# Three copies of sine products to the key blocks, issued by ScalarE instead of GpSimd

## Chip, cores and metric

One core of one Trainium2 chip. The metric is the device time of the whole kernel in microseconds (us); lower is better.

## What is computed

An attention-like recurrence with a complex decay, and then two mixture-of-experts layers. Only the first is touched by the change:

```python
for t in range(S):                       # S = 768, B = 4, H = 8, D = 48
    new_re = ar * S_re - ai * S_im       # decay of step t, normalised to magnitude < 0.999
    new_im = ar * S_im + ai * S_re
    S_re, S_im = new_re + kv, new_im     # kv: outer product of k[t] and v[t]
    y[t] = q[t] @ S_re
```

The result, as 3072 rows of 384, goes through a layer of 8 experts with fixed capacity (384 rows each) and through a second, gated one.

## The kernel before

**Chunks.** The 768 steps are cut into NC = 6 chunks of 128. Within a chunk the recurrence is a masked product of queries and keys, once both are multiplied by a running decay (`ep`, its inverse `en`) and by the cosine `cs` and sine `sn` of a running angle. These products are made with the 48 channels of several heads packed on 128 partitions, in two halves: half 0 holds batches 0 and 1, half 1 batches 2 and 3. For each half of a chunk, VectorE (DVE) makes four products (L1181), counted by the semaphore `products`: number a = 0 is the query with the cosine, 1 the query with the sine, 2 the key with the cosine, 3 the key with the sine.

**Packing.** TensorE needs each pair of heads on partitions 0 to 95: cosine part on 0 to 47, sine part on 48 to 95. DMA copies inside the on-chip memory take the products there. `blocks_of(n, g, a)` lists the copies of product a of half g in chunk n: 6 for a query product, 5 for a key product. The five of a key product are, in this order, a block of 32 partitions of all four end pairs (64 KB), then for each of the two heads of a pair one of 48 partitions (144 KB) and one of 16 partitions (16 KB). SyncE's DMA queue (SP) issues the cosine products (L254), counted by `packed0` and `packed1` for the halves. GpSimd (POOL) issues the sine products (L380, in `pack_sines`, order: half 0 a = 1, a = 3, half 1 a = 1, a = 3), counted by `sines_packed0` and `sines_packed1`. Each landed copy adds 16, so that 11 copies make 176 for a half of a chunk on either semaphore. ScalarE already issues five copies of this kind once, in chunk 0.

**Steps.** There are STEPS = 24 steps s, one for each chunk and batch. TensorE runs, for each, `scores(s)` (L827: queries against keys; 16 matmuls), `outer(s)` (L839), `rows(s)` (L854 and L860) and, one step late, `turn_x(s-1)` (L871). `scores(s)` first waits for `packed` and `sines_packed` of its half. In the last step of a chunk the order is outer, rows, scores of the next chunk's first batch, turn_x. The last chunk's steps, 20 to 23, have no outer product. Of it, `scores(20)` and `scores(21)` need half 0, `scores(22)` and `scores(23)` half 1.

**ScalarE's order.** In each step ScalarE copies keys out of PSUM (`take_keys`, L582, twice), then the finished rows (`take_rows(s-1)`, L590), then the turned rows (`take_x(s-2)`, L598), and issues the store of those (`store_x(s-2)`, L605). Between them it takes units of the next chunk's functions (`fill`). By step 19, the last of chunk 4, none of these are left.

After step 23 comes a search (which rows go to which expert, mostly DVE with short matmuls), and from then on TensorE multiplies by the expert weights until the end. GpSimd fills constant tables after its last packing copy and signals `tables`, for which the search waits.

Of the kernel before, what the change touches and what calls it, by code (L numbers as in the profile page):

```python
# [37 lines left out]
def build(nc, q, k, v, a_re, a_im, split, ends, w11, w12, sk2, g2, w21, w22, out, B, H, S, D):  # L38
    P = 128
    NC = S // P  # L40
# [37 lines left out]
    with ctx:  # L78
        ev = Events(nc, ctx)
# [117 lines left out]
        def by_tile(t, g):  # L197
            return half(t, g).rearrange("p (j t) -> p j t", t=P)

        def pair(b, i):  # L200

            g, one = divmod(b, 2)
            return 6 * g + 2 * i + one if i < 3 else TILES + 2 * g + one

        STEPS = B * NC
        PACKS, SINES = 16 * 11, 16 * 11

        def blocks_of(n, g, a):

            src, dst, width, row, step = ((ep, queries, QW, 0, P + SD), (qn, queries, QW, D, P + SD),  # L210
                                          (en, keys, KW, 0, P), (kn, keys, KW, D, P))[a]
            to, tiles = dst[n % 2].rearrange("p (j w) -> p j w", w=width), by_tile(src, g)
            six, two = slice(6 * g, 6 * g + 6), slice(TILES + 2 * g, TILES + 2 * g + 2)
            thirty_two = tiles[SD:P, 0:4, :]
            blocks = []
            if step == P:
                blocks.append((to[row:row + 32, two, :].rearrange("p j (e t) -> p (j e) t", e=2), thirty_two))
            for e in range(2):
                cols = slice(e * step, e * step + P)
                if step != P:  # L220
                    blocks.append((to[row:row + 32, two, cols], thirty_two[:, e:4:2, :]))
                blocks.append((to[row:row + D, six, cols], tiles[e * D:(e + 1) * D, :, :]))
                blocks.append((to[row + 32:row + D, two, cols], tiles[SD + 16 * e:SD + 16 * e + 16, 4:6, :]))
            return blocks
# [123 lines left out]
        def _(pool):  # L348
# [25 lines left out]
            def pack_sines(n, g, a):  # L374

                if n >= 2:
                    pool.wait_ge(ev("rows_ready"), B * (n - 1))
                pool.wait_ge(ev("products"), 4 * (2 * n + g) + a + 1)
                for dst, src in blocks_of(n, g, a):
                    pool.dma_start(dst, src).then_inc(ev(f"sines_packed{g}"), 16)  # L380

            for n in range(NC):
                if n + 1 < NC:
                    for g in range(2):
                        magnitude(n + 1, g)
                for g in range(2):
                    for a in (1, 3):
                        pack_sines(n, g, a)
                if n + 1 < NC:
                    for g in range(2):  # L390
                        log_steps(n + 1, g)
# [91 lines left out]
        def _(act):  # L483
# [92 lines left out]
            def take_keys(s, j):  # L576

                act.wait_ge(ev("masked"), 2 * s + j + 1)
                if s >= 1:
                    act.wait_ge(ev("outer_ready"), s)  # L580
                two = psum[:, 2 * j:2 * j + 2, P:P + 320].rearrange("p i (e w) -> p i e w", w=160)
                act.copy(keys_nat[:, j * 2 * KD:(j + 1) * 2 * KD].rearrange("p (i e w) -> p i e w", i=2, e=2),  # L582
                         two[:, :, :, 0:SD]).then_inc(ev("keys_turned"), 1)

            def take_rows(s):

                act.wait_ge(ev("rows_ready"), s + 1)
                if s >= 2:
                    act.wait_ge(ev("x_ready"), s - 1)
                act.copy(xT1[s % 2], bank[5 + s % 2]).then_inc(ev("rows_taken"), 1)  # L590

            def take_x(s):

                act.wait_ge(ev("x_ready"), s + 1)
                if s >= 2:
                    act.wait_ge(ev("logits_taken"), s - 1)
                    act.wait_ge(ev(f"rows_stored{s % 2}"), 16 * (s // 2))
                act.copy(x_rows[s % 2][:, :], bank[7][:, 0:(H // 2) * XW]).then_inc(ev("x_taken"), 1)  # L598

            def store_x(s):  # L600

                c, b = s // B, s % B
                n = b * NC + c
                act.wait_ge(ev("x_taken"), s + 1)
                act.dma_start(rows1[n * P:(n + 1) * P, :].rearrange("p (i w) -> p i w", w=SD),  # L605
                              x_rows[s % 2][:, :].rearrange("p (i w) -> p i w", w=XW)[:, :, 0:SD])\
                   .then_inc(ev(f"rows_stored{s % 2}"), 16)
# [28 lines left out]
            def fill(units):  # L636
                for _ in range(units):
                    next(stream, None)

            for s in range(STEPS):  # L640
                first, second, third, fourth = ((2, 0, 0, 0), (2, 3, 5, 0), (0, 2, 2, 2), (0, 2, 4, 0))[s % B]
                if s < STEPS - B:
                    fill(first)
                    take_keys(s, 0)
                    take_keys(s, 1)
                    fill(second)
                if s >= 1:
                    take_rows(s - 1)
                if s >= 2:
                    take_x(s - 2)  # L650
                if s < STEPS - B:
                    fill(third)
                if s >= 2:
                    store_x(s - 2)
                if s < STEPS - B:
                    fill(fourth)
# [124 lines left out]
            with act.Fori(0, n_pairs) as i:  # L781
                for p in (1, 0):
                    n = 2 * i + FIRST + 1 - p
# [4 lines left out]
        def _(pe):  # L788
            pe.wait_ge(ev("constants"), 1)

            def end_decays(c):

                if c == 0:
                    pe.wait_ge(ev("splits_in"), 32)
                pe.wait_ge(ev("at_end"), 2 * (c + 1))
                to = bank[0][0:SD, 2 * P - 32:2 * P].rearrange("p (h b) -> p h b", b=B)
                by_pair = to.rearrange("p (i e) b -> p i e b", e=2)

                def pick(m):
                    return ends_sb[:, m * SD:(m + 1) * SD]  # L800

                for e in range(2):
                    pe.matmul(by_pair[:, 0:3, e, :], pick(e), at_end.rearrange("p (i b) -> p i b", b=B), start=True, stop=True)  # L803
                for e in range(2):
                    pe.matmul(to[:, H - 2 + e, :].rearrange("p (g i) -> p g i", g=2), pick(2),
                              at_end[:, 0:2 * B].rearrange("p (i g e) -> p g i e", i=2, g=2)[:, :, :, e],
                              start=True, stop=False)
                    pe.matmul(to[:, H - 2 + e, :], pick(3 + e), at_end[:, 2 * B:3 * B], start=False, stop=True)

            def scores(s):  # L810
                c, b = s // B, s % B
                p, last = c % 2, c == NC - 1
                if s == 0:
                    pe.wait_ge(ev("units_set"), 2)
                pe.wait_ge(ev(f"packed{b // 2}"), PACKS * (c + 1))
                pe.wait_ge(ev(f"sines_packed{b // 2}"), SINES * (c + 1))
                for i in range(H // 2):
                    if i % 2 == 0 and s >= 1:
                        pe.wait_ge(ev("masked"), 2 * (s - 1) + i // 2 + 1)
                        pe.wait_ge(ev("keys_turned"), min(2 * (s - 1) + i // 2 + 1, 2 * (STEPS - B)))  # L820
                    if i == 0 and b == 0 and not last:
                        end_decays(c)
                    j = pair(b, i)
                    for e in range(2):
                        q0 = j * QW + (0, P + SD)[e]
                        from_, to, width = (q0, (0, 3 * P)[e], P) if last else (q0 - (0, SD)[e], (0, 288)[e], P + SD)
                        mm = pe.matmul(bank[i][:, to:to + width], keys[p][0:SD, j * KW + e * P:j * KW + (e + 1) * P],  # L827
                                       queries[p][0:SD, from_:from_ + width], start=True, stop=True)
                    if i % 2 == 1:
                        mm.then_inc(ev("scores"), 1)  # L830
# [34 lines left out]
            def turn_x(s):  # L865
# [7 lines left out]
                mm.then_inc(ev("x_ready"), 1)  # L873

            scores(0)
            for s in range(STEPS):
                if s % B < B - 1:
                    scores(s + 1)
                if s < STEPS - B:
                    outer(s)  # L880
                rows(s)
                if s % B == B - 1 and s + 1 < STEPS:
                    scores(s + 1)
                if s >= 1:
                    turn_x(s - 1)
# [798 lines left out]
```

## Time and profile before

| What | us |
|---|---|
| median of 3 runs | 870.0 |
| lowest and highest of them | 863.57, 870.48 |
| the profiled execution | 862.52 |
| its span, first to last instruction | 860.8 |
| TensorE busy in the span | 734.9 (85%) |
| DVE busy | 464.4 (54%) |
| ScalarE busy | 323.3 (38%) |
| GpSimd busy | 225.8 (26%) |

Times within the profiled execution are counted from the start of its span. The last chunk's packing lies at 235 to 256 us, the end of the attention part at about 276 us. The profile infers what released a wait from semaphore events; where it finds nothing, it writes "issue".

### The profile page before, as it was taken

Reading aid. Unit: us, or ns where it says so; the run is one execution under the profiler, and the core shown is the slowest. Engines: PE = TensorE matmul, PEld = TensorE weight load, DVE = VectorE, ACT = ScalarE, POOL = GpSimd, SP = SyncE. Lnnn points to the kernel's source line nnn. Section 1 sums busy time; section 2 is a strip of 40 time slices with the busy share of each in tenths; the row PEclk is TensorE's granted clock in tenths of the full one; section 3 lists DMA queues with packets and bytes.
Section 4 is the critical chain, followed back from the end, with each engine's and each line's share of the span. In section 5 each row is a group of like instructions: output and inputs, shape, how many; then the busy total and the mean of one; then the engine's idle time right before and its main releaser. Section 6 shows DMA issues by size and latency. Waiting matters only on the chain.

```text
span 860.8 us, 15002 instructions
## 1 busy us (share of the span) xinstructions
PE 734.9 (85%) x5481; PEld 549.4 (64%) x5481; DVE 464.4 (54%) x1212; ACT 323.3 (38%) x591; POOL 225.8 (26%) x285
## 2 busy tenths in 40 slices
PE   0067798789877329999999999999999999999997
PEld 0066787788876225666566656556656877788775
DVE  5989999989963573738373747474203500000000
ACT  8889898969712001121111111122121222222221
POOL 0464574655172010110102020202362210000000
PEclk9998999968989558999999999999999999999999
DMA  7193857656361040414141313145432999999991
GB/s 273 49 310 86 287 141 249 169 211 172 135 175 56 2 175 1 161 43 156 46 147 56 147 56 147 32 169 183 150 133 92 345 387 342 323 319 315 320 325 49
DMA packets 92828, 149.24 MB, mean 173 GB/s; under 512 B 21781, under 2 KB 70289, under 8 KB 92000
## 3 DMA queue, kind: packets, MB, share of 16 engines
q1 hardware_dynamic: 65584, 116.12, 39.2%
q0 software_dynamic: 11456, 24.03, 9.1%
q10 hardware_dynamic: 15728, 8.29, 3.3%
q8 instruction: 37, 0.61, 0.3%
q14 instruction: 23, 0.19, 0.1%
HBM read 112.58 MB, written 19.93 MB: 154 GB/s over the span
## 4 chain that ended last, share of the span: by engine, by line
PE 65%; DVE 23%; issue 5%; DMA 3%; ACT 2%; POOL 1%; SPq 1%; DVEq 0%; ACTq 0%; POOLq 0%
PE bank L941 16%; PE bank L954 15%; PE bank L1055 9%; PE bank L1064 9%; PE bank L893 5%; DVE arena L1181 3%; PE bank L827 2%; DVE arena L1141 2%; DVE arena L1212 2%; PE bank L978 2%; DVE arena L1156 2%; DVE arena L1228 2%; DMA arena<-sorted 2%; PE bank L930 1%; DVE arena L1147 1%
## 5 line engine op out<-in xcount | busy, mean ns | idle before, releaser
L941 PE MATMUL bank<-arena 128*128 128x384 f32 x384 | 143.9, 510 | 2.9 <-issue 2.8
L954 PE MATMUL bank<-arena 128*128 128x384 f32 x384 | 138.7, 496 | 0.0
L827 PE MATMUL bank<-arena 96*128 96x224 f32 (+1 forms) x384 | 89.5, 397 | 25.6 <-ACT arena L582 16.4
L827 PEld LDWEIGHTS bank<-arena 96*128 96x128 f32 x384 | 79.6, 227 | 29.9 <-issue 27.4
L1055 PEld LDWEIGHTS bank<-arena 128*128 128x128 f32 x816 | 94.1, 192 | 5.0 <-ACT arena L734 0.5
L1055 PE MATMUL bank<-arena 128*128 128x128 f32 x816 | 94.7, 275 | 0.3 <-ACT arena L734 0.3
L1064 PE MATMUL bank<-arena 128*128 128x384 f32 x272 | 93.4, 486 | 0.0
L941 PEld LDWEIGHTS bank<-arena 128*128 128x128 f32 x384 | 67.5, 191 | 36.8 <-issue 4.2
L1613 DVE SCALAR_TENSOR_TENSOR arena<-bank,arena 128x384 f32<-128x384 f32 x17 | 10.5, 617 | 149.0 <-PE bank L1064 149.0
L954 PEld LDWEIGHTS bank<-arena 128*128 128x128 f32 x384 | 67.9, 190 | 34.6
L380 POOL DMA_DIRECT2D arena<-arena x132 | 73.3, 568 | 51.6 <-DVE arena L1181 48.9
L446 POOL DMA_INDIRECT arena<-rows,arena x24 | 24.8, 1035 | 219.0 <-DVE arena L1401 213.8
L676 ACT ACTIVATE arena<-bank 128x384 f32<-128x384 f32 x64 | 31.4, 490 | 131.6 <-PE bank L941 131.6
L734 ACT ACTIVATE arena<-bank 128x128 f32<-128x128 f32 x136 | 35.7, 277 | 82.6 <-PE bank L1055 82.6
L1064 PEld LDWEIGHTS bank<-arena 128*128 128x128 f32 x272 | 49.1, 190 | 27.0
L893 PEld LDWEIGHTS bank<-arena 128*15 128x15 bf16 x1344 | 36.4, 88 | 40.6 <-DVE arena L1417 34.0
L468 POOL DMA_INDIRECT out<-arena x17 | 16.7, 982 | 159.6 <-DVEq L1617 139.5
L893 PE MATMUL bank<-arena 128*15 128x8 bf16 x1344 | 42.1, 166 | 18.0 <-DVE arena L1417 17.9
L803 PE MATMUL bank<-arena,ends_sb 128*96 128x12 f32 x20 | 2.8, 253 | 55.1 <-DMA arena<-arena 55.1
L365 POOL TENSOR_TENSOR arena<-arena 128x768 f32<-128x768 f32 x10 | 32.5, 3247 | 57.3 <-DVE arena L1149 57.3
L1423 DVE TENSOR_REDUCE arena<-bank 15x1 f32<-15x8 f32 x56 | 8.6, 154 | 70.1 <-PE bank L893 70.1
L669 ACT COPY arena<-bank 128x384 f32<-128x384 f32 x24 | 11.5, 478 | 92.9 <-PE bank L930 92.9
(266 smaller groups left out, 1176.7 us busy)
## 6 DMA issues: line engine op xcount, KB each, us to landing
arena<-in_moe_w SPq DMA_DIRECT2D x50, 1536.0 KB, 7.7
arena<-arena POOLq DMA_DIRECT2D x48, 144.0 KB, 3.3
arena<-arena SPq DMA_DIRECT2D x46, 144.0 KB, 3.5
arena<-in_v SPq DMA_DIRECT2D x6, 1024.0 KB, 9.6
arena<-in_a_re SPq DMA_DIRECT2D x12, 384.0 KB, 4.1
arena<-in_a_im SPq DMA_DIRECT2D x12, 384.0 KB, 5.0
arena<-in_q SPq DMA_DIRECT2D x12, 384.0 KB, 6.4
arena<-in_k SPq DMA_DIRECT2D x12, 384.0 KB, 7.0
```

The source lines that it names most:

```text
L365: pool.tensor_tensor(half(mg, g), half(mg, g), half(t1, g), ALU.add).then_inc(ev("mag2"), 1)
L380: pool.dma_start(dst, src).then_inc(ev(f"sines_packed{g}"), 16)
L446: pool.indirect_dma_start(out=xe[p][:, t * DM:(t + 1) * DM], out_offset=None, in_=rows1, in_offset=bass.IndirectOffsetOnAxis(ap=toks_i[:, ...
L676: act.activation(hT[n % 2][:, f * CAP:(f + 1) * CAP], pP[f % 2][:, 0:CAP], ACT.Relu)\
L734: act.activation(hT[p][:, f * P:(f + 1) * P], slot_hidden[f % 4][:, 0:P], ACT.Relu).then_inc(ev("relu2"), 1)
L827: mm = pe.matmul(bank[i][:, to:to + width], keys[p][0:SD, j * KW + e * P:j * KW + (e + 1) * P], queries[p][0:SD, from_:from_ + width], sta ...
L893: mm = pe.matmul(search_bank[0:TH, counts_at:counts_at + E], cmp_[:, n * TH:(n + 1) * TH], co[:, n * E:(n + 1) * E], start=(n == 0), stop= ...
L941: mm = pe.matmul(pP[f % 2][:, 0:CAP], w1_sb[p][:, kt * FF + f * P:kt * FF + (f + 1) * P], xeT[p][:, kt * CAP:(kt + 1) * CAP], start=(kt == ...
L954: mm = pe.matmul((pY, pKV)[m % 2][:, 0:DM], hT[p][:, f * CAP + t * P:f * CAP + (t + 1) * P], w2_sb[p][:, f * DM:(f + 1) * DM], start=(f == ...
L1055: mm = pe.matmul(slot_hidden[f % 4][:, 0:P], w1_sb[p][:, kt * FF + f * P:kt * FF + (f + 1) * P], xeT[p][:, kt * P:(kt + 1) * P], start=(kt ...
L1064: mm = pe.matmul((pY, pKV)[p][:, 0:DM], hT[p][:, f * P:(f + 1) * P], w2_sb[p][:, f * DM:(f + 1) * DM], start=(f == 0), stop=(f == FT - 1))
L1181: dve.tensor_tensor(half(dst, g), half(src, g), half(wave, g), ALU.mult).then_inc(ev("products"), 1)
```

## The change

In the last chunk, for half 0 and the key's sine product (a = 3), the first three of the five copies (64, 144 and 16 KB) are taken from GpSimd's list and are issued by ScalarE, in step 19 after its `take_keys` and ahead of `take_rows(18)`. ScalarE first waits for the steps of chunk 3 to have read the buffer (`rows_ready`) and for the product. The three are counted by `packed0` in place of `sines_packed0`, and the numbers that `scores` waits for are adapted.

```diff
+        SHARED = 3
+
+        def packs_by(c, g):
+            return PACKS * (c + 1) + (16 * SHARED if (c, g) == (NC - 1, 0) else 0)
+
+        def sines_by(c, g):
+            return SINES * (c + 1) - (16 * SHARED if (c, g) == (NC - 1, 0) else 0)
...
-                for dst, src in blocks_of(n, g, a):
+                shared = SHARED if (n, g, a) == (NC - 1, 0, 3) else 0
+                for dst, src in blocks_of(n, g, a)[shared:]:
                     pool.dma_start(dst, src).then_inc(ev(f"sines_packed{g}"), 16)
...
+                if s == STEPS - B - 1:
+                    act.wait_ge(ev("rows_ready"), B * (NC - 2))
+                    act.wait_ge(ev("products"), 4 * (2 * (NC - 1)) + 4)
+                    for dst, src in blocks_of(NC - 1, 0, 3)[:SHARED]:
+                        act.dma_start(dst, src).then_inc(ev("packed0"), 16)
                 if s >= 1:
                     take_rows(s - 1)
...
-                pe.wait_ge(ev(f"packed{b // 2}"), PACKS * (c + 1))
-                pe.wait_ge(ev(f"sines_packed{b // 2}"), SINES * (c + 1))
+                pe.wait_ge(ev(f"packed{b // 2}"), packs_by(c, b // 2))
+                pe.wait_ge(ev(f"sines_packed{b // 2}"), sines_by(c, b // 2))
```

## Rows read from the trace of the kernel before

**Rows 1.** Chain of waits, 242 to 256 us; columns: start us, us, what.
```profile
242.51 3.66 DMA arena<-arena
246.16 3.94 issue
250.11 3.75 PE bank L827 x16
```

**Rows 2.** Timeline, TensorE, 250 to 263 us; start, us, line, idle before.
```profile
250.11 3.75 PE L827 MATMUL bank<-arena 96*128 96x128 f32 x16 [5.25 <-issue]
253.65 1.88 PE L871 MATMUL bank<-split_sb,arena 128*128 128x104 f32 x8
255.32 2.62 PE L827 MATMUL bank<-arena 96*128 96x128 f32 x16
...
260.76 1.97 PE L827 MATMUL bank<-arena 96*128 96x128 f32 x16
```

**Rows 3.** Timeline, packing copies issued by GpSimd and by SyncE's queue, 235 to 252 us.
```profile
236.90 0.55 POOL L380 DMA_DIRECT2D arena<-arena  x1 [18.13 <-DVE arena L1181]
240.05 11.59 POOL L380 DMA_DIRECT2D arena<-arena  x21 [2.61 <-issue]
...
235.50 15.95 SPq L254 DMA_DIRECT2D arena<-arena  x22
```

**Rows 4.** DMA issues of single copies, 242 to 251 us; size, us to landing.
```profile
rows<-x_rows ACTq DMA_DIRECT2D x1, 192.0 KB, 4.4
arena<-arena SPq DMA_DIRECT2D x1, 16.0 KB, 3.7
arena<-arena POOLq DMA_DIRECT2D x1, 64.0 KB, 3.2
arena<-arena POOLq DMA_DIRECT2D x1, 144.0 KB, 3.6
arena<-arena POOLq DMA_DIRECT2D x1, 16.0 KB, 3.5
...
arena<-arena POOLq DMA_DIRECT2D x1, 16.0 KB, 4.9
...
arena<-arena SPq DMA_DIRECT2D x1, 16.0 KB, 4.8
```

**Rows 5.** Timeline, ScalarE, 240 to 246 us.
```profile
240.23 1.07 ACT L582 COPY arena<-bank 128x384 f32<-128x384 f32 x2 [4.08 <-DVE arena L1228]
241.21 0.59 ACT L590 COPY arena<-bank 128x512 f32<-128x512 f32 x1
...
242.24 0.52 ACTq L605 DMA_DIRECT2D rows<-x_rows  x1
244.90 0.58 ACT L590 COPY arena<-bank 128x512 f32<-128x512 f32 x1 [2.70 <-PE bank L860]
```

**Rows 6.** Timeline, DVE: products 2 and 3 of half 0.
```profile
237.66 1.83 DVE L1181 TENSOR_TENSOR arena<-arena 128x768 f32<-128x768 f32 x2
```

**Rows 7.** Busy by stretch: PE, PEld, DVE, ACT, POOL; then PEclk, DMA share, GB/s.
```profile
240.00:245.00 5.00, 4.60 (x58) 4.14 (x56) 4.93 (x8) 1.95 (x5) 4.95 (x9) 1.00 0.76 205
245.00:250.00 5.00, 0.00 (x0) 0.00 (x0) 2.46 (x5) 0.49 (x1) 5.00 (x10) 0.98 0.89 245
```

**Rows 8.** Timeline, TensorE: two earlier idle times, at 132 and 170 us.
```profile
135.20 3.26 PE L827 MATMUL bank<-arena 96*128 96x224 f32 x16 [2.92 <-ACT arena L582]
...
174.68 6.24 PE L827 MATMUL bank<-arena 96*128 96x224 f32 x16 [4.92 <-ACT arena L582]
```

**Rows 9.** Busy by stretch, columns as in rows 7: clock and the long last stretch.
```profile
131.00:135.00 4.00, 1.28 (x11) 1.11 (x9) 3.93 (x8) 2.93 (x6) 1.98 (x2) 1.00 1.08 288
...
174.90:188.40 13.50, 13.50 (x71) 12.43 (x70) 11.20 (x16) 7.81 (x13) 3.92 (x3) 0.50 0.68 255
...
249.93:256.70 6.77, 6.59 (x31) 6.62 (x32) 2.60 (x5) 0.51 (x1) 5.44 (x26) 0.50 0.47 125
...
328.40:860.00 531.60, 523.00 (x3505) 354.59 (x3504) 196.88 (x762) 109.75 (x300) 86.28 (x86) 1.00 0.51 180
```

## The prediction

> **What bounds the kernel now.** I read the page first. It says that TensorE is the busiest engine over the span and that GpSimd works a quarter of the time, which tells nothing of one short stretch, so I went to the place of the change: the chain of waits, and then the timeline of each engine from 235 to 262 us.
>
> TensorE stands idle for 5.25 us ahead of `scores(20)`, which starts at 250.11 [rows 2]; its work before ended at 244.86. That hole is on the chain of waits [rows 1]. What fills it is the question. The chain names a copy issued by SyncE's queue that lands at 246.16 (242.51 + 3.66), and then 3.94 us of "issue", a wait that it can't attribute. `scores(20)` has just one other wait that can be open so late: `sines_packed0`, the copies of GpSimd. They can be placed. GpSimd issues one copy at 236.90, stands 2.61 us, and issues 21 more from 240.05 in 11.59 us, 0.552 us each [rows 3]. Half 0 has eleven sine copies, so its last is the tenth of the 21: it starts at 240.05 + 9 x 0.552 = 245.02. It is a 16 KB copy, and the one issued there takes 4.9 us to land [rows 4]: 249.9, which is 0.2 us ahead of the first matmul. So the gate is the last of GpSimd's copies of half 0, some 3.8 us after SyncE's, and neither ScalarE nor TensorE.
>
> The product that the last five copies take is long there: products 2 and 3 of half 0 are made from 237.66 to 239.49 [rows 6], and GpSimd gets to the first copy of product 3 (the sixth of the 21) only at 240.05 + 5 x 0.552 = 242.81. GpSimd's queue of issues, then, sets the time, together with how long a copy takes to land.
>
> **The change part by part.**
>
> *Removed from GpSimd:* three of the five copies of product 3, at 242.81 to 244.47. The last copy of half 0 moves up by 3 x 0.552 = 1.66 us, from 245.02 to 243.36. I assume the same time to land, 4.9 us, so 248.3, and TensorE starts 0.2 us later, at 248.45. That is a gain of 1.66 us. The bounds of the landing come from [rows 4]: with the 3.5 us of the other 16 KB copy of the same product, it would land at 246.9, and the gain would be 3.1 us. At the other end the DMA engines are so loaded that a copy issued earlier lands no earlier, and the gain is 0. I take 4.9 us, since the two last copies of a half that end such a burst take 4.9 and 4.8 us [rows 4], and the same copy is still the last of its half.
>
> *Added to ScalarE:* two waits and three issues. Its key copies end at 241.30, and `take_rows(18)` begins at 241.21 [rows 5] (starts and ends overlap a little there). The product is there since 239.49 [rows 6], 1.8 us earlier, and the rows of chunk 3 are far in the past, so the waits cost nothing. One issue costs ScalarE 0.52 us by the store at 242.24 [rows 5]; three cost 1.6 us, from 241.3 to 242.9. The third starts at about 242.3. With 3.2 to 4.9 us to land [rows 4] the three are there by 245.5 to 247.2, ahead of the 248.3 of GpSimd's last. SyncE's half of `packed0` lands at 246.16 as before. So the gate stays `sines_packed0`.
>
> *Moved behind them on ScalarE:* `take_rows(18)`, `take_x(17)` and its store start 1.6 us later: 242.9 in place of 241.21, the store at 243.9 in place of 242.24. Who waits for them? `take_rows(18)` frees the bank of `rows(20)` and feeds `turn_x(18)`, both behind `scores(20)` on TensorE, at 248.45 or later. `take_x(17)` feeds a short DVE reduction that stands behind the products. ScalarE itself then waits 2.70 us for `rows(19)` ahead of its copy at 244.90 [rows 5]; the delay of 1.6 us fits into that. Price nothing; if that cover were gone, 1.6 us.
>
> *The rest of GpSimd's list:* half 1 comes up to 1.66 us earlier too, then the tables. Neither is waited for: the last copies of half 1, issued by either queue at about 251, land in 4.8 us [rows 4], at 255.6 to 256, and `scores(22)` starts at 260.76 [rows 2]. Moved up by 1.7 us it would start at 259.1, still 3 us behind them.
>
> *Is the gain kept?* From 250.11 to 276 us TensorE's work is in one chain, the search follows when the last rows are done, and from 328 us on TensorE is busy for 523.0 of 531.6 us at full clock [rows 9]. Nothing stands there that runs on its own clock and could take the 1.7 us back. The sum is -1.66 us on 862.5 us of the profiled execution, 0.2%: 860.9. The median of the three runs is 7.5 us above that execution, and the three themselves are 6.9 us apart; the same 1.7 us off the median gives 868.3.
>
> **TensorE's clock.** The idle time has a second price. The granted clock falls to its lower level (0.50, 1.2 GHz) just ahead of `scores(20)` and stays there from 249.93 to 256.70 [rows 9]. The 16 matmuls of `scores(20)` take 3.75 us, those of `scores(21)` 2.62, and the same 16 at full clock 1.97 us [rows 2]: 1.8 and 0.65 us lost, and some 0.7 us more on the 8 of `turn_x` between them (1.88 us here), 3.1 us in all. Would an idle time of 5.25 - 1.66 = 3.6 us keep the clock up? An earlier one of 2.92 us did (1.00 in the stretch 131 to 135), one of 4.92 us didn't: the 16 matmuls after it took 6.24 us where they take 3.26 [rows 8, 9]. 3.6 us lies between, nearer to the first, but no row shows one of that length. I don't count this into the sum.
>
> **The rivals.**
>
> *The DMA engines bind, and the gain is small.* The engines are busy 0.76 of 240 to 245 us and 0.89 of 245 to 250 us [rows 7]. If bytes set the time, all copies issued before the last one must go through first, whoever issues them. The free share is 0.24 x 5 = 1.2 us in the first five microseconds and 0.11 x 5 = 0.55 us in the second, and the moved copies can only fill the first: gain 0 to 1.2 us, about 0.5, so 869.5. For it: landing takes 4.9 us for 16 KB. Against it: single copies issued a little earlier land in 3.2 to 3.6 us, and whether it is 16 or 144 KB makes little difference [rows 4], so there is little queue. The Trainium skill (DMA: Bandwidth & Descriptors, "Issuing engines are not separate DMA queues") says that copies issued by these three engines interleave on the same 16 DMA engines, so that spreading the issues saves issue time alone; by that rule alone it is the 1.66 us of issue or, with full engines, this rival. No row here tells which.
>
> *The clock stays up.* The 1.66 us and the 3.1 us, 4.8 us: 865.2.
>
> *Slower: a longer stretch at the lower clock.* The resumed work meets the clock's fall at another point. After the idle time of 4.92 us the clock was low for the whole of 174.90 to 188.40, 13.5 us [rows 9], against 6.8 us after this one. If the last chunk got such a stretch, 6.7 us more of dense TensorE work would run at half speed and cost 3.4 us: +1.7 us net, 871.7. It decides once the low stretch is over 3.3 us longer than now (half of that is the 1.66 us). Against it: the matmuls here are the same dense ones that brought the clock back after 6.8 us.
>
> *The change doesn't reach the gate.* If SyncE's part of `packed0`, or ScalarE's copies in it, landed only at 250, the time would not move. The landing at 246.16 [rows 1] and 3.7 us for the last of them [rows 4] leave 3.8 us of room, so I give this little.
>
> **How the numbers follow.** Forecast (gain of 1.0 to 3.1 us, likeliest 1.7): 0.58. DMA engines bind, gain under 1.0: 0.16. Clock stays up, gain over 3.1: 0.14. Longer low clock, slower by up to 2: 0.08. Gate not reached: 0.04. All of these lie within 0.6% of the time before, and about 1% (8.7 us) is what a measurement of this kernel can tell from no change. Only the scatter between runs can carry a median past it: of the four executions shown two are near 863 and two near 870, so that a median of the lower kind would be 863.57 - 1.7 = 861.9, or 0.9% below 870.0, and with 3.1 us of gain 860.5, past 1%. Faster by over 1%: 0.07; slower by over 1%: 0.02; within: 0.91. The range takes that lower kind at its low end, 860.5, and the slower rival at its high one, 871.7.
>
> **What would show it.** After the change: GpSimd's last copy of half 0 starts 1.7 us earlier after its 21-row (now 18); three copies on ScalarE's queue at 241.3 to 242.9, in about 0.52 us each; `take_rows(18)` 1.6 us later with no one waiting; TensorE's idle time ahead of `scores(20)` 3.6 us, ended by the copy that GpSimd issues last; the 16 matmuls after it 3.75 us if the clock fell, about 2 if not. It is wrong if the landing of that last copy stretches beyond 6.6 us (then nothing is gained), if ScalarE stands at its new wait, if the three copies land after GpSimd's last, or if `scores(22)` gets an idle time ahead of it.

## The result, and the profile after

The changed kernel takes 865.05 us (median of 20 runs, 860.24 to 869.71), the kernel before 869.05 us (20 runs, 863.57 to 870.77). The measured ratio is 0.9962, with a 95% interval of 0.9946 to 0.9978: 3.3 us faster, between 1.9 and 4.7 (the medians by themselves are 4.0 us apart). The time lies in the range of the prediction and the sign is right; the likeliest gain, 1.7 us, was half of the measured one and just outside its interval. The range, 860.5 to 871.7 us, took in no change and a slower kernel too, so that the hit says little of the mechanism.

In the profiled execution the span is 860.2 us, only 0.6 us below that of before. Most of what the change gains is there at 276 us, and most of it is gone again at the end, lost after about 700 us. Each part has its lines.

Timeline of TensorE in the changed kernel (`scores` is L840 now, `turn_x` L884), to be read beside [rows 2]:

```profile
247.60 2.02 PE L840 MATMUL bank<-arena 96*128 96x128 f32 x16 [2.56 <-DMA arena<-arena]
249.46 1.04 PE L884 MATMUL bank<-split_sb,arena 128*128 128x104 f32 x8
250.33 1.97 PE L840 MATMUL bank<-arena 96*128 96x128 f32 x16
...
256.41 2.05 PE L840 MATMUL bank<-arena 96*128 96x128 f32 x16 [1.13 <-DMA arena<-arena]
```

The idle time ahead of `scores(20)` went from 5.25 to 2.56 us. The 16 matmuls take 2.02 us, not 3.75: the clock didn't fall. The granted clock, the number before the last two, is 1.00 where [rows 9] has 0.50:

```profile
247.60:256.50 8.90, 7.77 (x81) 7.31 (x81) 4.11 (x9) 1.59 (x3) 7.52 (x30) 1.00 0.76 172
```

And there is a new idle time of 1.13 us ahead of `scores(22)`.

Timelines of GpSimd, of ScalarE's queue and of SyncE's queue, beside [rows 3, 5]:

```profile
237.08 0.55 POOL L388 DMA_DIRECT2D arena<-arena  x1 [19.32 <-DVE arena L1194]
240.24 3.91 POOL L388 DMA_DIRECT2D arena<-arena  x7 [2.61 <-issue]
244.96 6.08 POOL L388 DMA_DIRECT2D arena<-arena  x11 [0.81 <-DVE arena L1194]
...
241.07 1.98 ACTq L659 DMA_DIRECT2D arena<-arena  x3
243.16 0.58 ACT L598 COPY arena<-bank 128x512 f32<-128x512 f32 x1 [1.67 <-issue]
...
235.68 16.36 SPq L261 DMA_DIRECT2D arena<-arena  x22
```

GpSimd's eight copies of half 0 are the first row and the x7 of the second; the last of them starts at 243.6. The next row has half 1, which now waits 0.81 us for its product: GpSimd is no longer behind. ScalarE's three take 1.98 us.

Single copies in the changed kernel, the last of half 0 on each of the three queues, beside [rows 4] (size, us to landing):

```profile
arena<-arena ACTq DMA_DIRECT2D x1, 16.0 KB, 4.3
arena<-arena SPq DMA_DIRECT2D x1, 16.0 KB, 4.5
arena<-arena POOLq DMA_DIRECT2D x1, 16.0 KB, 3.9
```

ScalarE's is there at about 246.7, SyncE's (issued at 242.84) at 247.3, GpSimd's at 247.5. In the kernel before it was SyncE's at 246.16 and GpSimd's at 250.0. The queues are level now: SyncE's landing took 3.7 us and takes 4.5, GpSimd's took 4.9 and takes 3.9.

The chain of waits of the changed kernel names the new wait (start, us, what):

```profile
251.43 4.93 DMA arena<-arena
256.37 0.04 issue
256.41 1.60 PE bank L840 x12
```

It is SyncE's last copy of half 1. Its 22 copies take 16.36 us to issue, 15.95 before, and the last lands at 256.4, where TensorE is now early enough to wait for it.

The search starts at 271.85 us, in the kernel before at 276.12: 4.27 us earlier, and the first of the 18 slots (the equal pieces into which the second expert layer's work is cut) follows 390.3 us later in the one and 390.4 us later in the other. From there on the traces part. A slot takes 10.85 us of TensorE's work unless it waits for its rows. TensorE's waits for those rows, the first line of the kernel before, the second of the changed one (us in total, times, longest):

```profile
PE bank L1049 <- DMA arena<-sorted: 1.0, 2, 0.7
```

```profile
PE bank L1062 <- DMA arena<-sorted: 3.7, 5, 1.3
```

From the start of the first slot to that of the last it is 2.8 us more than 17 x 10.85 in the kernel before and 6.4 us in the changed one; the part of this beyond the waits wasn't followed up. So 4.27 - 0.1 - 3.6 = 0.6 us is left in this pair of executions. Whether that is the change's doing was the first thing to test.

### The profile page after: what moved, and what is told of

Read it like the earlier page. It is cut to its first block, busy times and chain, and to the rows that moved or that the text cites. A ratio compares the mean times of both kernels' runs of the same rounds, so it can differ in the third digit from the quotient of the medians.

```text
span 860.2 us, 15003 instructions
## 1 busy us (share of the span) xinstructions
PE 735.1 (85%) x5481; PEld 547.6 (64%) x5481; DVE 464.0 (54%) x1212; ACT 322.8 (38%) x591; POOL 224.2 (26%) x282
## 4 chain that ended last, share of the span: by engine, by line
PE 62%; DVE 22%; DMA 6%; issue 4%; SPq 3%; ACT 2%; POOL 1%; ACTq 0%; DVEq 0%; POOLq 0%
PE bank L954 16%; PE bank L967 15%; PE bank L1068 8%; PE bank L1077 8%; PE bank L906 5%; DMA arena<-sorted 4%; PE bank L840 3%; SPq L261 3%; DVE arena L1169 2%; DVE arena L1194 2%; DVE arena L1154 2%; PE bank L991 2%; DVE arena L1225 2%; DMA arena<-arena 2%; DVE arena L1241 1%
## 5 line engine op out<-in xcount | busy, mean ns | idle before, releaser
L840 PE MATMUL bank<-arena 96*128 96x224 f32 (+1 forms) x384 | 92.4, 405 | 21.0 <-ACT arena L590 13.4
L840 PEld LDWEIGHTS bank<-arena 96*128 96x128 f32 x384 | 81.8, 230 | 26.1 <-issue 18.4
L1626 DVE SCALAR_TENSOR_TENSOR arena<-bank,arena 128x384 f32<-128x384 f32 x17 | 10.5, 617 | 151.4 <-PE bank L1077 151.4
L906 PEld LDWEIGHTS bank<-arena 128*15 128x15 bf16 x1344 | 36.4, 88 | 40.7 <-DVE arena L1430 33.5
```

The lines of the kernel that those rows point to most:

```text
L906: mm = pe.matmul(search_bank[0:TH, counts_at:counts_at + E], cmp_[:, n * TH:(n + 1) * TH], co[:, n * E:(n + 1) * E], start=(n == 0), stop= ...
```

## The experiments

The whole time of one and the same kernel scatters by 7 to 12 us, and most of what is tested here is worth 1 to 3. So each kernel was also read in its profile, from one common point: the start of GpSimd's first packing copy of the last chunk (T0), which none of the edits moves. Columns: from T0 to `scores(20)`; TensorE's idle time just ahead of it; the time of its 16 matmuls, about 2.0 us at full clock (2.4 GHz) and 3.75 at the lower one; from T0 to the search; and the extra time of the 18 slots. The times from T0 and the slots' extra are differences of starts in the timelines. The last column has the ratio to the kernel before of the same comparison, with its interval.

| Kernel | T0 | to scores(20) | idle | 16 matmuls | to search | slots' extra | ratio |
|---|---|---|---|---|---|---|---|
| before | 236.90 | 13.21 | 5.25 | 3.75 | 39.2 | 2.8 | |
| before_again | 239.15 | 13.17 | 5.21 | 3.75 | 38.8 | 9.2 | 1.001 (0.998 to 1.004) |
| changed | 237.08 | 10.52 | 2.56 | 2.02 | 34.8 | 6.4 | 0.996 (0.995 to 0.998) |
| after_again | 236.48 | 10.44 | 1.27 | 2.02 | 33.8 | 6.5 | 0.997 (0.994 to 1.000) |
| clock_before | 236.50 | 13.51 | 1.33 | 2.02 | 36.4 | 5.9 | 0.998 (0.995 to 1.002) |
| clock_after | 238.02 | 10.62 | 0.00 | 2.05 | 35.0 | 8.5 | 0.996 (0.993 to 1.000) |
| gone3 | 242.69 | 9.70 | 0.53 | 2.05 | 34.3 | 7.5 | 0.995 (0.992 to 0.998) |
| share1 | 241.32 | 11.50 | 2.33 | 3.75 | 37.5 | 4.7 | 0.998 (0.995 to 1.001) |
| share5 | 242.72 | 11.04 | 1.88 | 3.65 | 35.6 | 6.4 | 0.996 (0.993 to 0.999) |
| half1 | 238.52 | 10.57 | 2.61 | 2.02 | 33.5 | 6.6 | 0.997 (0.994 to 0.999) |
| half1_clock | 237.64 | 10.90 | 1.44 | 2.75 | 35.4 | 4.2 | 0.994 (0.990 to 0.997) |
| early_before | 241.29 | 12.36 | 4.40 | 3.58 | 36.9 | 3.8 | 1.000 (0.997 to 1.002) |
| early_after | 240.62 | 10.62 | 1.46 | 2.05 | 34.4 | 5.5 | 0.998 (0.995 to 1.001) |
| balanced | 240.79 | 12.15 | 2.98 | 3.75 | 37.8 | 2.9 | 0.999 (0.996 to 1.002) |

**The kernel before once more.** No edit.

> The kernel before itself, profiled once more. Times below are counted from the start of GpSimd's first packing copy of the last chunk. Two questions. (1) The gate: scores(20) should start 13.2 to 13.5 us after that copy as in the two executions seen (before, and the one with filled idle time), and the search 39.2 us after it if the clock fell again, 36.4 if not. (2) The last stretch: 18 slots from 666 us on took 2.8 us more than 17 times 10.85 us in the one profile of before, and 5.9 to 8.5 us in five profiles of other kernels. Theory S (scatter of each execution, in waits for the row copies of a slot): before shows 5 to 8 us now. Rival (the earlier start of the changed kernels is lost there): it shows about 3 us again. Ratio 1.000.

The gate repeats within 0.04 us, and the clock fell again. The slots cost 9.2 us more than 17 x 10.85 this time; its waits:

```profile
PE bank L1049 <- DMA arena<-sorted: 6.6, 6, 1.5
```

So the last stretch of one and the same kernel differs by 6.4 us between two executions. The 3.6 us that seemed lost there are scatter of this kind, not shown to be a cost of the change. T0 itself differs by 6 us over the table, for kernels that are the same up to it (but for one added copy in three of them). These two together are as large as the scatter of the whole time.

T0 goes with TensorE's clock in the chunks ahead. The granted clock over the first 235 us is 0.93 in the kernel before (T0 at 236.90) and 0.87 in share5 (T0 at 242.72): 34 and 61 us at the lower level. Over the 14 profiles T0 and this time at the lower level have a correlation of 0.87. The whole time does the same: in the 114 executions of the kernel before that were measured beside the experiments, it falls as the mean granted clock of the execution rises (correlation -0.66). So part of the scatter goes with the clock. The waits of the last stretch don't: the granted clock is 1.00 from the first slot to 860 us in before and to 868 us in before_again.

**The changed kernel once more.** No edit.

> The changed kernel once more, to see which of its two gains repeats. Theory A (issue queue): the last copy of half 0 on GpSimd's queue starts at about 243.5 us, scores(20) at 247.5 to 248.5, in each execution. Theory B (clock): half of the 4.3 us by which the attention part ended earlier came from TensorE's clock staying up in this one execution (16 matmuls of scores(20) in 2.02 us, not 3.75); it depends on where the idle time of 2.6 us falls, and the execution profiled now may have it or not. Time against before: A alone -2.5 us (ratio 0.997), A and B -4.3 us (0.995).

Both gains are there again: 10.44 us to the gate, the clock up. The new wait ahead of `scores(22)` is 0.23 us here, 1.13 in the first profile, which is the 1.0 us between 33.8 and 34.8. The ratio, 0.997, agrees with the first, but its interval reaches 1.000.

**Does the clock cost anything on the path?** TensorE gets work in its idle time: the matmuls of `outer(19)` again, three times, into a bank that nobody reads.

```diff
+            def keep_clock(times):
+                c, b = NC - 2, B - 1
+                pe.wait_ge(ev("masked"), 2 * (STEPS - B))
+                pe.wait_ge(ev("keys_turned"), 2 * (STEPS - B))
+                for _ in range(times):
+                    for h in range(H):
+                        pe.matmul(bank[3][0:SD, h * HD:(h + 1) * HD], keys_nat[:, h * SD:(h + 1) * SD],
+                                  vn[c % 2][:, (b * H + h) * HD:(b * H + h + 1) * HD], start=True, stop=True)
...
+                if s == STEPS - B - 1:
+                    keep_clock(3)
```

> The kernel before, unchanged in its copies, with 24 matmuls (three times those of the outer product of step 19, into a bank that nobody reads) put into TensorE's idle time ahead of scores(20), so that the clock has no reason to fall. Theory B (the clock is worth 3.1 us here): scores(20) still starts at about 250.1, takes 1.9 to 2.1 us, scores(22) starts 3 us earlier than before, time -3 us (ratio 0.9965). Rival (the clock costs nothing on the path, since masks and copies set the pace): scores(22) within 1 us of before, ratio 1.000. Should the filling end later than the copies land, scores(20) starts later instead.

```profile
244.39 4.29 PE L871 MATMUL bank<-arena 128*96 128x64 f32 x48
250.01 2.02 PE L827 MATMUL bank<-arena 96*128 96x128 f32 x16 [1.33 <-issue]
251.87 1.04 PE L880 MATMUL bank<-split_sb,arena 128*128 128x104 f32 x8
252.74 1.97 PE L827 MATMUL bank<-arena 96*128 96x128 f32 x16
```

Those are the added matmuls, the gate 0.3 us later than before, and then `scores(20)`, `turn_x(18)` and `scores(21)` at full clock (granted 1.00 from 249.90 to 256.70). The search starts 2.8 us earlier after T0 than in the first profile of before, and 3.1 us earlier counted from the gate (2.8 against before_again). The price of the clock, worked out as 3.1 us in the prediction, is right in size and lies on the path. The ratio, 0.998 with an interval on both sides of 1, is too coarse to confirm it. The two profiles carry it.

**The same in the changed kernel**, with `keep_clock(1)`.

> The changed kernel with 8 such matmuls (1.5 us) in the idle time of 2.6 us ahead of scores(20). Theory: where the clock already stayed up nothing is to be gained; where it fell in some executions, the mean gains. Expected against before: -4.3 us (ratio 0.995), equal to the changed kernel in its profiled execution; if the changed kernel's clock falls in most executions, 1 to 2 us better than it.

As expected for an execution whose clock stays up anyway: 35.0 us to the search, and no gain over it. The wait ahead of `scores(22)` is 1.19 us here.

**What do the three copies cost the others on the DMA engines?** They are left out, and `packed0` is counted without them.

```diff
-            return PACKS * (c + 1) + (16 * SHARED if (c, g) == (NC - 1, 0) else 0)
+            return PACKS * (c + 1)
...
-                    for dst, src in blocks_of(NC - 1, 0, 3)[:SHARED]:
-                        act.dma_start(dst, src).then_inc(ev("packed0"), 16)
```

> The changed kernel with the three copies left out altogether (GpSimd issues two of the five, ScalarE none), so the keys of the last chunk's first half are partly those of an earlier chunk; this is the part that is left out. It tells what the three copies on ScalarE's queue cost the others. Theory A (the gate is now shared by GpSimd's last and SyncE's last of half 0, both slowed by the extra queue): SyncE's last copy lands at 246.2 as in the kernel before (not 247.4), GpSimd's last at 247.0, scores(20) starts at 247.1. Rival (landing does not depend on the number of queues in use): SyncE's last still lands at about 247.4 and scores(20) starts at 247.5.

Counted from T0, the theory expected the gate at 10.0 us and the rival at 10.4. It is at 9.70, when SyncE's last copy lands; GpSimd's last took only 2.9 us. With the three on ScalarE's queue SyncE's last lands at 10.2 to 10.6 in six profiles, and GpSimd's takes 3.4 to 4.3 us (10.2 and 3.9 in the first). So the three copies cost SyncE's last 0.6 to 0.9 us and GpSimd's 0.5 to 1.3 us, part of what the issue slots bring. The run takes away their bytes and their queue at once, so it doesn't tell which of the two the others paid for.

**One copy moved.** `SHARED = 1`.

> One copy (64 KB) moved to ScalarE instead of three. GpSimd's last copy of half 0 starts 0.55 us earlier than in the kernel before. Theory A (time to land stays 4.9 us, as the prediction took it): scores(20) starts 12.6 to 12.7 us after GpSimd's first packing copy (before: 13.2; three moved: 10.5). Theory C (the landing itself gets shorter, since GpSimd's last copy no longer meets the same neighbours): 11.6 to 12.2 us. Time: -0.6 us (ratio 0.9993) if the clock still falls, up to -4 if not.

11.50 us, below even the lower end of theory C, and far from the 12.6 of theory A. GpSimd's last copy starts 0.55 us earlier and lands after 3.7 us, not 4.9. This is the step at which the prediction went wrong: the time to land isn't a constant of that copy. The clock fell here, after a shorter idle time than in the kernel before:

```profile
252.82 3.75 PE L840 MATMUL bank<-arena 96*128 96x128 f32 x16 [2.33 <-issue]
```

**All five moved.** `SHARED = 5`.

> All five copies of the product moved to ScalarE. GpSimd's last of half 0 then lands before 246.5 us. Theory A, the queue of issues alone: the gate is ScalarE's fifth copy or SyncE's eleventh, at about 247.4 to 247.9, scores(20) starts 10.4 to 10.9 us after GpSimd's first packing copy, no better than with three (10.5); three is where the queues are level. Rival (GpSimd's is still the late one with three moved): with five the start comes 0.5 us or more earlier, at 10.0 or below. Time within 0.5 us of the changed kernel.

11.04 us, 0.5 worse than with three and a little beyond the 10.9 of theory A. ScalarE needs 3.59 us for five issues, and its fifth lands 4.3 us after its start, the last of all. Three is about where the queues are level. The clock fell in this one too, and the 16 matmuls took 3.65 us after an idle time of 1.88 us:

```profile
253.76 3.65 PE L840 MATMUL bank<-arena 96*128 96x128 f32 x16 [1.88 <-DMA arena<-arena]
```

**The new wait ahead of scores(22).** SyncE gives three of its copies of half 1 to ScalarE.

```diff
-                    for dst, src in blocks_of(n, g, a):
+                    given = 3 if (n, g, a) == (NC - 1, 1, 2) else 0
+                    for dst, src in blocks_of(n, g, a)[given:]:
                         sp.dma_start(dst, src).then_inc(ev(f"packed{g}"), 16)
...
                     take_rows(s - 1)
+                if s == STEPS - B:
+                    act.wait_ge(ev("products"), 4 * (2 * (NC - 1) + 1) + 3)
+                    for dst, src in blocks_of(NC - 1, 1, 2)[:3]:
+                        act.dma_start(dst, src).then_inc(ev("packed1"), 16)
```

> The changed kernel with only the relief of SyncE's queue for half 1 (ScalarE issues three of its copies in step 20), without the added matmuls. Theory: the gate of scores(20) is untouched (10.4 to 10.9 us after GpSimd's first packing copy), TensorE's clock stays up as in the three executions with this arrangement and no added matmuls, there is no idle time ahead of scores(22), and the search starts 33.3 to 33.8 us after that copy (changed kernel 34.8 and 33.8). Rival (the added matmuls were what made the combined kernel 5.6 us faster than before in its comparison): this one is back at -3 us. Ratio to before 0.994 to 0.996; a difference of 1 us between them lies inside the intervals seen so far.

```profile
249.09 2.02 PE L845 MATMUL bank<-arena 96*128 96x128 f32 x16 [2.61 <-DMA arena<-arena]
250.95 1.04 PE L889 MATMUL bank<-split_sb,arena 128*128 128x104 f32 x8
251.82 1.97 PE L845 MATMUL bank<-arena 96*128 96x128 f32 x16
255.64 1.14 PE L889 MATMUL bank<-split_sb,arena 128*128 128x104 f32 x8
256.61 2.00 PE L845 MATMUL bank<-arena 96*128 96x128 f32 x16
```

The last row is `scores(22)`, with no idle time ahead of it, and the search starts 33.5 us after T0, the earliest of all. The wait is shown to be SyncE's queue. The ratio is that of the changed kernel; a gain of 0.2 to 1.2 us (the wait in the four profiles of the changed arrangement without this edit) can't be seen in it.

**The same, with `keep_clock(1)`.**

> The changed kernel with two additions. SyncE gives the first three of its five copies of half 1's key and cosine product to ScalarE (issued in step 20 after take_rows(19)), since SyncE's last copy of half 1 ends an idle time of 0.2 to 1.2 us ahead of scores(22) now; and 8 matmuls into an unread bank stand in the idle time ahead of scores(20). Theory: SyncE's last copy lands 1.5 us earlier, no idle time ahead of scores(22), search starts 33.5 us after GpSimd's first packing copy (changed kernel: 34.8 and 33.8 in two executions, before 39.2). Rival (the 16 DMA engines are the bound of half 1): the copies land where they did and the idle time stays 0.5 to 1.2 us. Time 0.5 to 1 us below the changed kernel, ratio to before 0.994 to 0.996.

Again no idle time ahead of `scores(22)`, but the clock fell all the same during `scores(20)` (2.75 us for the 16 matmuls), after 1.57 us of added work and 1.44 us of idle time, and 35.4 us is worse than without the addition. So the addition doesn't hold the clock up for sure. The measured ratio, 0.994 (862.88 against 868.31 us), is the lowest of all. Its interval holds that of the changed kernel, and nothing in its attention part explains it; I take it as scatter, its slots were quick (4.2 us).

**GpSimd's pause.** In every profile GpSimd stands 2.61 us between its first and second packing copy of the last chunk [rows 3]. An added copy in its idle time ahead was to tell whether the pause comes by count.

```diff
+                if n == NC - 2:
+                    pool.wait_ge(ev("log_steps"), 2 * NC)
+                    pool.dma_start(by_tile(t1, 1)[0:D, :, :], by_tile(t1, 0)[0:D, :, :]).then_inc(ev("extra"), 16)
+            pool.wait_ge(ev("extra"), 16)
```

> The kernel before with one more copy on GpSimd, 144 KB between two buffers that are dead by then, issued in GpSimd's idle time ahead of the last chunk. In every execution so far GpSimd stood 2.61 us between its first and second packing copy of the last chunk, its 111th and 112th of 132, and never elsewhere. Theory R (the pause comes after a fixed number or volume of copies): it moves onto the boundary behind the added copy, ahead of the first needed one, where GpSimd is idle anyway; its last copy of half 0 starts 5.6 us after its first packing copy (now 8.1), the gate passes to SyncE's last, and scores(20) starts 10.0 to 10.6 us after the first packing copy (now 13.2): the same gain as the change, by one added copy. Rival I (the pause belongs to this place of the code or to what DVE does then): 2.61 us stays between the first and the second, 13.2. Time: R -3 us (ratio 0.996), I 1.000.

```profile
222.28 0.53 POOL L394 DMA_DIRECT2D arena<-arena  x1 [0.29 <-POOL arena L372]
241.29 0.55 POOL L380 DMA_DIRECT2D arena<-arena  x1 [18.48 <-DVE arena L1185]
244.46 11.63 POOL L380 DMA_DIRECT2D arena<-arena  x21 [2.62 <-issue]
```

The first row is the added copy. The pause stays where it was. The theory of a count falls; what makes the pause is open. `scores(20)` came 0.8 us earlier all the same, since GpSimd's last copy took 4.1 us to land in this execution.

> The changed kernel with the same added copy. If the pause moves away, GpSimd's last of half 0 lands by 245 us, and the gate is SyncE's last (247.4 us in the changed kernel's profile) alone: scores(20) 10.2 to 10.5 us after GpSimd's first packing copy, as in the changed kernel (10.4 to 10.5). That would show that the change and the added copy buy the same time once. Rival: both gains add, 8.9 us or less. Time within 1 us of the changed kernel.

The pause stayed here too (2.62 us), so this is the changed kernel once more, and it repeats: 10.62 us, full clock.

**Everything together**: the added copy, `SHARED = 1`, three of SyncE's copies of half 0 on ScalarE ahead of its key copies, three of half 1.

> All that was found put together: the added copy, so that GpSimd's pause lies in idle time; ScalarE issues three of SyncE's copies of half 0 (product 2) ahead of its key copies, one of GpSimd's (product 3) behind them, and three of SyncE's of half 1. Expected: the three queues end half 0 at about 245.5 to 246 us, scores(20) starts 9.0 to 9.7 us after GpSimd's first packing copy, no idle time ahead of scores(22), search 32.3 to 33.5 us after it (before 39.0, changed 33.8 to 34.8). Time against before -5 us (ratio 0.994). Rival (the 16 DMA engines, busy 0.9 and more there, are the bound by now): scores(20) stays at 10.2 or later, the copies take 4.5 to 5 us to land instead.

12.15 us, and the clock fell. It rested on the pause being gone. With the pause, nine of GpSimd's ten copies of half 0 stand behind it, and the last lands after 4.4 us at 252.8. The relief of SyncE was of no use. It shows once more which queue is the late one. No version clearly faster than the changed kernel was found.

## Why the prediction was right, and where it was short

**The gate: right.** The prediction read "issue" after SyncE's landing as GpSimd's last copy of half 0, from a count of copies and a landing time. The start of `scores(20)` follows that copy as it is moved by one (share1), three (the change) and back (balanced), until SyncE's and ScalarE's are as late (share5, gone3).

**The issue slots: right.** Three copies of 0.56 us went from GpSimd's list, and its last started 6.5 us after T0 instead of 8.1: 1.6 us. The first pieces on GpSimd's side are as worked out.

**The landing: the step that failed.** "I assume the same time to land, 4.9 us." It took 3.4 to 4.3 us in the six profiles with three copies moved (3.9 and 3.8 in the two of the changed kernel itself), and with that the gate moved by 2.7 us (13.2 to 10.5), not 1.66: 1.6 us of it is issue, 1.1 us the shorter landing. The bound drawn from the other 16 KB copy, 3.5 us and a gain of 3.1, held it; the choice between the bounds was wrong. The reason given for the choice, that the last of a half takes 4.8 to 4.9 us, holds for half 0 in the old order (4.9, 4.9 and 5.2 us, but 4.1 in early_before) and was carried over to the new one. For half 1 it was one execution: GpSimd's last took 4.8 us there and 3.2 to 3.5 us in the three other profiles with the old order.

What the 4.9 us were can be seen in the semaphore. A landed copy adds 16 in single steps, and the profile puts the steps down to the copies in the order of issue, so the last copy's landing is the time of the last of the 176 steps, whichever copy it belongs to. In the kernel before 174 of them are there at T0 + 11.85, 3.7 us after the last issue, and the last two come at 12.89 and 13.12; in before_again it is 11.87, then 12.83 and 13.08. In the changed kernel no step stands apart, and the last comes at 10.43. So two late steps out of 176 held TensorE up by some 1.2 us in these two executions. In clock_before it is a tail of eight steps, from 11.84 to 13.42. Why they come late in the old order, and not in the new one, isn't settled. The load of the DMA engines didn't fall: their share, the number before the last, is 0.93 in the kernel before (first line) and 1.14 in the changed one (second line; it can exceed 1). So the simple form of the rival "the DMA engines bind" is out: it would have given less than 1.2 us.

```profile
244.90:247.50 2.60, 0.00 (x0) 0.00 (x0) 2.56 (x5) 0.58 (x1) 2.60 (x6) 1.00 0.93 252
```

```profile
244.90:247.50 2.60, 0.14 (x4) 0.00 (x0) 2.56 (x5) 0.58 (x1) 2.53 (x5) 1.00 1.14 279
```

**Something of that rival is real.** SyncE's last copy of half 0 lands 0.9 us later than before (1.1 in the second pair), counted from T0, and gone3 shows 0.6 to 0.9 us to be the three copies' doing. The Trainium skill (DMA: Bandwidth & Descriptors, "Issuing engines are not separate DMA queues") has the copies of all queues on the same 16 engines, so that only issue time is saved. The later landing on SyncE's queue agrees with the shared engines. That nothing but issue time is saved doesn't agree: the gate moved by 2.7 us, of which 1.6 are issue, and the measurement decides.

**ScalarE: right but for the size.** Its wait was met on arrival, and nothing was waiting for `take_rows(18)`. Its issues took 0.66 us each, not 0.52, and 0.72 in share5 and 0.77 in after_again. SyncE's queue was busy beside them, but it was so beside the store of 0.52 us too; why they take longer isn't shown.

**The clock: mispriced as a chance.** The 3.1 us was a rival with a chance of 0.14, and it is what happened: the profiles of the changed kernel are those of "the clock stays up", not of the forecast. In the profiles with the change's arrangement and nothing added on TensorE (changed, after_again, early_after, half1) the clock stayed up in four of four; with that of before (before, before_again, early_before) it fell in three of three. The prediction expected an idle time of 3.6 us, between one that kept the clock and one that didn't [rows 8, 9]; since the landing was shorter too, it became 2.56 and 1.27 us. That was the same mistake counted twice. But the length of the idle time alone doesn't decide: 2.61 us kept the clock (half1), and 2.98, 2.33, 1.88 and 1.44 us lost it (balanced, share1, share5, half1_clock). With an idle time over 4 us it fell in three profiles of three, with one under 3 us in four of eleven. So a shorter idle time makes the fall rarer; that the change always prevents it isn't shown.

**The rest: one wait was missed.** "Still 3 us behind them": `scores(22)` would start at 259.1 with the copies there at 256. An idle time ahead of `scores(22)` was among the prediction's own signs of being wrong, and it came. The prediction counted 1.7 us of shift, not 4.5, and it took SyncE's times as fixed while its queue got slower. The wait of 0.2 to 1.1 us in the two profiles of the changed kernel gives part of the gain back.

The corrected sum, from T0 to the search: 2.7 us for the gate, 3.1 for the clock, less 0.2 to 1.1 for the new wait, 4.7 to 5.6. The profiles show 38.8 to 39.2 before and 33.8 to 34.8 after, 4.0 to 5.4. Measured over the whole kernel it is 3.3 us (1.9 to 4.7), and 2.6 in the second comparison (0.997 of 867.98). Both are below the lower end. That the clock falls in some executions of the changed kernel, or stays up in some of before, would explain it. The mean granted clock of whole executions tells roughly how often. In after_again, early_after and half1 it is 0.0034, 0.0017 and 0.0027 above the kernel before of the same comparison, 0.0026 on average with a standard error of 0.0009. One stretch of 6.8 us less at the lower level makes 6.8 x 0.5 / 862 = 0.0039. By this estimate the change saves the fall in about two executions of three (0.4 to 0.9 of them by the standard error): 2.7 + 0.67 x 3.1 less 0.2 to 1.1 is 3.7 to 4.6 us, inside the measured interval.

## What to carry to other kernels

Where several queues must all land before a matmul, write down for each its last issue and its landing: moving copies pays until the queues are level, and then the next gate is the one that has been slowed. An idle time of TensorE of a few microseconds is to be priced twice, by itself and by the matmuls at the lower clock behind it, and a small cut may win both; give that case a fair chance. A landing time read once is no constant: take the spread of like copies as the range, and read a second profile before resting a sum on one. Where several copies count on one semaphore, the last landing is that of the slowest part of any of them.

## What the runs showed of the hardware that was not expected

- The last copy of half 0 on GpSimd's queue, 16 KB inside the on-chip memory, took from 2.9 (gone3) to 5.2 us (clock_before) to land, where the 144 KB copy ahead of it took 3.2 to 3.5 us in the four profiles with the old order and 4.1 us in the changed one.
- In the kernel before, the last two of the 176 semaphore steps of GpSimd's copies of half 0 came 1.0 and 1.3 us after the 174th (1.0 and 1.2 us in before_again); in the changed kernel there was no such gap.
- Issues on ScalarE's queue cost 0.52 us for a single store of 192 KB (242.24 us in the kernel before) and 0.66 to 0.77 us each for three or five packing copies in a row.
- GpSimd's pause of 2.61 or 2.62 us after the first packing copy of the last chunk is there in all 14 profiles, wherever the copy stands in time and whatever was issued ahead of it.
- The clock's fall isn't given by the length of the idle time alone: it stayed up over 2.61 us and fell over 1.44 us.
- The scatter between executions of one kernel goes in part with the clock: 34 us at the lower level ahead of the last chunk with T0 at 236.90, 61 us with T0 at 242.72.
